# New instruction orders for the first two units, and a finer wait ahead of two ScalarE operations

**Profiler page.** One profiled execution on the slowest core, in us unless ns is written; L12 is line 12 of the kernel. 1 busy time (PEld: TensorE's weight loads), 2 busy tenths in 40 slices (PEclk: granted clock), 3 DMA queues, 4 the chain that ended last, 5 costly groups with the idle time before them and its releaser, 6 DMA issues.

```text
span 1027.1 us, 16241 instructions
## 1 busy us (share of the span) xinstructions
PE 954.8 (93%) x6304; PEld 866.9 (84%) x6304; DVE 636.3 (62%) x1084; ACT 561.8 (55%) x897; POOL 37.3 (4%) x76
## 2 busy tenths in 40 slices
PE   0589797998999999999999999999999999999998
PEld 0478796997999999989999999888888888888886
DVE  6888697876968778688644576544434454454443
ACT  8668567567578677686543575334233243243322
POOL 0301001000010010010100000000000000000000
PEclk9859899898999999999999999999999999999999
DMA  6755617337265073190440352001001010010000
GB/s 197 183 187 92 128 66 93 125 55 127 66 78 150 11 103 126 31 151 11 56 81 2 101 169 67 19 0 62 1 20 43 1 62 1 0 62 1 31 1 32
DMA packets 35683, 71.69 MB, mean 70 GB/s; under 512 B 4208, under 2 KB 20720, under 8 KB 35568
## 3 DMA queue, kind: packets, MB, share of 16 engines
q1 hardware_dynamic: 32304, 60.90, 23.1%
q0 software_dynamic: 3264, 9.44, 6.8%
HBM read 42.01 MB, written 9.44 MB: 50 GB/s over the span
## 4 chain that ended last, share of the span: by engine, by line
PE 75%; DMA 8%; DVE 5%; ACT 4%; issue 4%; SPq 1%; POOL 1%; ACTq 0%; DVEq 0%; POOLq 0%
PE acc L1130 11%; PE hps L1110 11%; PE acc L1132 11%; PE acc L1131 11%; PE hps L1112 11%; PE hps L1111 11%; DMA kT<-kq 5%; PE aps L1061 4%; PE aps L1090 3%; PE aps L1083 2%; DMA qT<-t_a 2%; ACT L656 1%; POOL kT L628 1%; PE aps L1065 1%; DMA sides<-sides_dram 1%
## 5 line engine op out<-in xcount | busy, mean ns | idle before, releaser
L760 ACT ACTIVATE sp<-hps 128x512 f32<-128x512 f32 x96 | 57.5, 599 | 221.9 <-PE hps L1112 221.9
L970 DVE SCALAR_TENSOR_TENSOR sp<-hps,sp 128x384 f32<-128x384 f32 (+1 forms) x224 | 136.3, 608 | 51.7 <-ACT sp L753 42.6
L981 DVE TENSOR_SCALAR gh<-sp 128x512 fp32r<-128x512 f32 x96 | 41.0, 427 | 202.3 <-PE acc L1132 202.3
L1130 PE MATMUL acc<-gh,wb_h 128*128 128x384 f32 x384 | 135.9, 354 | 2.9 <-DVE gl L988 2.5
L1132 PE MATMUL acc<-gh,wb_l 128*128 128x384 f32 x384 | 130.1, 339 | 0.0
L1131 PE MATMUL acc<-gl,wb_h 128*128 128x384 f32 x384 | 130.0, 339 | 0.0
L1130 PE MATMUL acc<-gh,wa_h 128*128 128x512 f32 x288 | 112.0, 389 | 0.0
L1131 PE MATMUL acc<-gl,wa_h 128*128 128x512 f32 x288 | 112.0, 389 | 0.0
L1132 PE MATMUL acc<-gh,wa_l 128*128 128x512 f32 x288 | 112.0, 389 | 0.0
L1061 PE MATMUL aps<-qT,kT 96*128 96x128 f32 x384 | 60.0, 310 | 55.7 <-DMA qT<-qq 35.7
L1061 PEld LDWEIGHTS aps<-qT,kT 96*128 96x128 f32 x384 | 57.2, 222 | 57.8 <-issue 57.5
(11 more groups left out here) (131 smaller groups left out, 2029.0 us busy)
## 6 DMA issues: line engine op xcount, KB each, us to landing
stage<-w_in_dram SPq DMA_DIRECT2D x16, 384.0 KB, 3.9
stage<-w_out_dram SPq DMA_DIRECT2D x16, 384.0 KB, 3.4
vs<-v_in_dram SPq DMA_DIRECT2D x24, 224.0 KB, 2.8
qq<-qT_in_dram SPq DMA_DIRECT2D x8, 576.0 KB, 4.2
kq<-kT_in_dram SPq DMA_DIRECT2D x8, 576.0 KB, 6.2
y<-y_sb SPq DMA_DIRECT2D x24, 192.0 KB, 5.9
x_in<-y SPq DMA_DIRECT2D x6, 768.0 KB, 5.2
out_dram<-y_sb SPq DMA_DIRECT2D x18, 256.0 KB, 2.3
```

Source lines behind the costliest of these rows:

```text
L970: V.scalar_tensor_tensor(whole, hps[g % 3][:, 0:width(u)], 0.0, whole, ALU.max, ALU.add).then_inc(g_sum, 1)
L1130: MM(ps, w_h[:, f, d, :], gh[:, g % 2, 0:n], start=f == 0, stop=False)
```

**Starting point.**

| | before |
|---|---|
| time, median of 3 (lowest to highest) | 1027.68 us (1026.73 to 1027.96) |
| the profiled execution, its span | 1028.85 us, 1027.1 us |
| mean granted clock of TensorE | 0.973 |
| TensorE busy | 954.8 us (93%) |
| VectorE, ScalarE busy | 636.3 us (62%), 561.8 us (55%) |
| TensorE's first S product, first H block | 35.66 us, 70.73 us |
| blocks P.2 and H.6 begin (clock 1.00 in 80 to 90 us) | 88.06 us, 89.62 us |

**Task.**

```python
mag = np.sqrt(a_re * a_re + a_im * a_im)
scale = np.minimum(mag, 0.999) / (mag + 1e-06)
a_re_n, a_im_n = (a_re * scale, a_im * scale)
for t in range(S):
    new_re = ar * S_re - ai * S_im
    new_im = ar * S_im + ai * S_re
    kv = np.einsum('bhd,bhe->bhde', k[:, :, t], v[:, :, t])
    S_re, S_im = (new_re + kv, new_im)
    y[:, :, t] = np.einsum('bhd,bhde->bhe', q[:, :, t], S_re)
...
h = x @ w_in                      
g = np.maximum(h, 0.0) + np.log1p(np.exp(-np.abs(h)))
x = g @ w_out
...
h = x @ w_in
g = np.where(h > 0.0, h, alpha * (np.exp(np.minimum(h, 0.0)) - 1.0))
out = g @ w_out
```

**Modification.** The written lists now reach to the end of unit 1, 32 steps, and are in another order. The tables for the later units have new values, `stores` and `move` can stand in the lists, and the table's loops begin at `FIRST_STEPS`. Of the next unit's `abs_re`, the wait for all 23 VectorE operations of the unit before is cut to a wait for its `qc` and `kc`, and `ln_re` waits for `qs` and `ks`.

```diff
@@ -97,8 +97,11 @@
 PREP_ACT = {"abs_re": -2.0, "ln_re": -1.5, "inv_re": -1.0, "sq_re": 0.5, "sq_im": 1.0, "atan": 2.0, "ln_w": 3.0, "inv_mag": 4.5,
             "ln_eps": 5.0, "exp_up": 8.5, "exp_down": 9.0, "abs_turn": 10.0, "cos": 10.5, "sin": 10.51}
 
-PREP_START = {2: (4.0, 0.45), 3: (19.0, 0.7), 4: (32.0, 0.75), 5: (47.0, 0.95)}
-CHUNK_START = {2: (20.0, 2.4), 3: (32.5, 3.5), 4: (48.5, 3.5), 5: (65.5, 3.6)}
+FIRST_UNITS = 2
+FIRST_STEPS = FIRST_UNITS * FT
+
+PREP_START = {3: (18.5, 0.55), 4: (34.5, 0.65), 5: (48.0, 1.0), 6: (62.5, 0.9)}
+CHUNK_START = {3: (35.5, 3.0), 4: (49.5, 3.8), 5: (65.0, 3.8), 6: (81.5, 3.8)}
 ITEMS = {("S", 0): 0.0, ("S", 1): 0.14, ("T", 0): 0.27, ("T", 1): 0.41, ("Y", 0): 0.59, ("G", 0): 0.77}
 
 
...
-sq.0 r.0 t.0 mc.0 s.0 r.1 t.1 lscan.0 s.1 sgn.0 clamp.0 h1.0 lcarry.0 least.0 bad.0 h2.0 sq.1 pscan.0 sq.2 mc.1 sgn.1 wrap1.0 qd.0
-wrap2.0 r.2 pcarry.0 t.2 kd.0 h1.1 s.2 mc.2 lscan.1 h2.1 kc.0 sgn.2 qc.0 ks.0 pscan.1 clamp.1 qs.0 h1.2 wrap1.1 lcarry.1 least.1
-bad.1 wrap2.1 h2.2 qd.1 pcarry.1 kd.1 lscan.2 pscan.2 clamp.2 kc.1 lcarry.2 least.2 bad.2 qc.1 W wrap1.2 S0.0 S1.0 flag.0 qs.1
...
+sq.0 mc.0 r.0 t.0 s.0 lscan.0 sq.1 clamp.0 sgn.0 h1.0 lcarry.0 least.0 bad.0 h2.0 qd.0 pscan.0 mc.1 wrap1.0 kd.0 wrap2.0 sq.2 r.1
+pcarry.0 t.1 mc.2 lscan.1 s.1 clamp.1 qc.0 kc.0 sgn.1 ks.0 qs.0 h1.1 r.2 lcarry.1 least.1 bad.1 t.2 h2.1 s.2 pscan.1 sgn.2 wrap1.1
+qd.1 wrap2.1 kd.1 pcarry.1 lscan.2 h1.2 clamp.2 qc.1 lcarry.2 least.2 bad.2 kc.1 h2.2 S0.0 S1.0 flag.0 qd.2 ks.1 qs.1 pscan.2 kd.2
+wrap1.2 wrap2.2 pcarry.2 Y0.0 W qc.2 kc.2 W G0.0 qs.2 ks.2 S0.1 S1.1 flag.1 W W sq.3 r.3 mc.3 Y0.1 t.3 G0.1 s.3 S0.2 flag.2 S1.2
+lscan.3 sgn.3 clamp.3 h1.3 Y0.2 lcarry.3 least.3 bad.3 G0.2 h2.3 pscan.3 kd.3 add.0 wrap1.3 hi.0 wrap2.3 lo.0 pcarry.3 add.1 add.2
+W hi.1 hi.2 lo.1 qd.3 kc.3 lo.2 W qc.3 add.3 hi.3 W lo.3 add.4 W add.5 hi.4 W lo.4 W hi.5 W add.6 lo.5 ks.3 hi.6 qs.3 lo.6 add.7
+hi.7 sq.4 add.8 lo.7 W hi.8 r.4 lo.8 add.9 mc.4 hi.9 t.4 lo.9 add.10 s.4 add.11 hi.10 W lo.10 sgn.4 W h1.4 S0.3 flag.3 S1.3
+lscan.4 add.12 hi.11 W W G0.3 Y0.3 h2.4 S0.4 clamp.4 lo.11 lcarry.4 least.4 bad.4 S1.4 pscan.4 hi.12 wrap1.4 lo.12 Y0.4 wrap2.4
+G0.4 kd.4 pcarry.4 S0.5 S1.5 add.13 add.14 hi.13 hi.14 lo.13 lo.14 add.15 Y0.5 kc.4 hi.15 lo.15 qd.4 qc.4 add.16 qs.4 hi.16 lo.16
+add.17 ks.4 add.18 hi.17 lo.17 r.5 hi.18 lo.18 add.19 hi.19 sq.5 lo.19 t.5 add.20 mc.5 hi.20 add.21 lo.20 hi.21 s.5 lscan.5 add.22
+clamp.5 S0.6 flag.4 sgn.5 S1.6 lcarry.5 least.5 bad.5 lo.21 h1.5 hi.22 h2.5 Y0.6 G0.6 add.23 lo.22 kd.5 S0.7 S1.7 pscan.5 wrap1.5
+wrap2.5 pcarry.5 Y0.7 hi.23 lo.23 G0.7 add.24 hi.24 S0.8 kc.5 S1.8 ks.5 add.25 lo.24 hi.25 Y0.8 lo.25 add.26 add.27 hi.26 lo.26
...
+sq_re.0 abs_re.0 sq_im.0 ln_re.0 ln_w.0 inv_re.0 sq_re.1 inv_mag.0 ln_eps.0 sq_im.1 TRIG atan.0 EXP exp_up.0 abs_re.1 exp_down.0
+ln_re.1 ln_w.1 abs_re.2 sq_re.2 ln_re.2 sq_im.2 inv_re.1 inv_mag.1 ln_w.2 ln_eps.1 abs_turn.0 TRIG cos.0 atan.1 sin.0 EXP inv_re.2
+inv_mag.2 exp_up.1 ln_eps.2 exp_down.1 TRIG atan.2 W abs_turn.1 cos.1 EXP exp_up.2 exp_down.2 TRIG sin.1 W T0.0 W W W Y0.0 T1.0
+abs_turn.2 cos.2 sin.2 abs_re.3 W EXP ln_re.3 sq_re.3 T0.1 sq_im.3 inv_re.3 T1.1 ln_w.3 Y0.1 inv_mag.3 ln_eps.3 TRIG atan.3 T0.2 W
...
 FIRST_PE = """
-S0.0 S1.0 T0.0 T1.0 Y0.0 G0.0 S0.1 S1.1 T0.1 T1.1 Y0.1 G0.1 S0.2 S1.2 T0.2 T1.2 Y0.2 H.0 H.1 H.2 H.3 H.4 P.0 H.5 G0.2 P.1 P.2 H.6
-P.3 H.7 P.4 H.8 H.9 P.5 H.10 P.6 S0.3 P.7 S1.3 H.11 T0.3 T1.3 Y0.3 G0.3 H.12 P.8 S0.4 H.13 S1.4 P.9 T0.4 P.10 T1.4 Y0.4 H.14 P.11
-G0.4 S0.5 S1.5 P.12 Y0.5 H.15 H.16 P.13 P.14 P.15 H.17 H.18
+S0.0 S1.0 T0.0 T1.0 Y0.0 G0.0 S0.1 S1.1 T0.1 T1.1 Y0.1 G0.1 S0.2 S1.2 T0.2 T1.2 Y0.2 G0.2 H.0 H.1 H.2 H.3 P.0 H.4 P.1 H.5 P.2 H.6
+P.3 H.7 P.4 H.8 P.5 H.9 P.6 H.10 P.7 H.11 P.8 H.12 P.9 H.13 S0.3 S1.3 T0.3 H.14 T1.3 Y0.3 G0.3 H.15 S0.4 S1.4 T0.4 P.10 T1.4 Y0.4
+P.11 G0.4 S0.5 S1.5 P.12 Y0.5 P.13 H.16 P.14 P.15 H.17 H.18 P.16 H.19 H.20 P.17 H.21 P.18 H.22 P.19 H.23 P.20 H.24 S0.6 S1.6 T0.6
+H.25 T1.6 Y0.6 G0.6 P.21 S0.7 S1.7 P.22 T0.7 T1.7 Y0.7 G0.7 H.26 S0.8 S1.8 T0.8 P.23 T1.8 Y0.8 H.27 P.24 H.28 P.25 H.29 P.26 H.30
+P.27 H.31 P.28 H.32 P.29 P.30 P.31 H.33 H.34 G0.8
 """.split()
 
 FIRST_SP = """
-W qk.0 W const v.0 v.1 v.2 W W a.1 W qc.0 qs.0 qc.1 W qs.1 general.0 v.3 qc.2 W qs.2 general.1 qk.1 W v.4 W a.2 general.2 W W W W
-W v.5 qc.3 W qs.3 qk.2 W general.3 v.6 general.4 v.7 general.5 v.8
+W qk.0 W const v.0 v.1 v.2 W W W qc.0 qs.0 a.1 qc.1 general.0 qs.1 W qc.2 v.3 W qs.2 general.1 W qk.1 v.4 W general.2 W a.2 v.5 W
+W qc.3 W W qs.3 W W qk.2 a.3 general.3 v.6 general.4 v.7 general.5 v.8 qc.4 qs.4 stores.0 qk.3 general.6 v.9 general.7 v.10
+general.8 v.11
 """.split()
 
...
@@ -667,10 +682,12 @@
                     else:
                         act.wait_ge(a_loaded, 32 * (u + 1))
                         for before in passes_of(u - 1):
-                            act.wait_ge(prep[before], len(DVE_OPS))
+                            act.wait_ge(prep[before], max(dve_n(part, before) for part in ("qc", "kc")))
                     last = A(z, a_r, ACT.Abs)
                 elif what == "ln_re":
                     acted("abs_re")
+                    for before in passes_of(u - 1) if u > 0 else ():
+                        act.wait_ge(prep[before], max(dve_n(part, before) for part in ("qs", "ks")))
                     last = A(x, z, ACT.Ln, bias=tiny[:, 0:1])
                 elif what == "inv_re":
                     acted("ln_re")
...
```

More of the change, by code:

```diff
@@ L125, in chunk_times @@
     times = []
-    for u in range(2, NU):
+    for u in range(FIRST_UNITS + 1, NU):
         start, each = CHUNK_START.get(u, (FT * (u - 1) + 2.0, 3.67))
@@ L142 @@
 FIRST_DVE = """
-sq.0 r.0 t.0 mc.0 s.0 r.1 t.1 lscan.0 s.1 sgn.0 clamp.0 h1.0 lcarry.0 least.0 bad.0 h2.0 sq.1 pscan.0 sq.2 mc.1 sgn.1 wrap1.0 qd.0
-wrap2.0 r.2 pcarry.0 t.2 kd.0 h1.1 s.2 mc.2 lscan.1 h2.1 kc.0 sgn.2 qc.0 ks.0 pscan.1 clamp.1 qs.0 h1.2 wrap1.1 lcarry.1 least.1
-bad.1 wrap2.1 h2.2 qd.1 pcarry.1 kd.1 lscan.2 pscan.2 clamp.2 kc.1 lcarry.2 least.2 bad.2 qc.1 W wrap1.2 S0.0 S1.0 flag.0 qs.1
-ks.1 wrap2.2 qd.2 pcarry.2 kd.2 W kc.2 Y0.0 G0.0 ks.2 qc.2 W qs.2 W S0.1 S1.1 flag.1 W r.3 sq.3 t.3 mc.3 Y0.1 s.3 G0.1 W S0.2
@@ L147 @@
[L147 to L150, removed]
@@ L151 @@
-least.4 bad.4 wrap2.4 add.13 Y0.5 add.14 hi.13 pcarry.4 hi.14 lo.13 kd.4 lo.14 add.15 add.16 hi.15 lo.15 hi.16 lo.16 kc.4 ks.4
-add.17
+sq.0 mc.0 r.0 t.0 s.0 lscan.0 sq.1 clamp.0 sgn.0 h1.0 lcarry.0 least.0 bad.0 h2.0 qd.0 pscan.0 mc.1 wrap1.0 kd.0 wrap2.0 sq.2 r.1
+pcarry.0 t.1 mc.2 lscan.1 s.1 clamp.1 qc.0 kc.0 sgn.1 ks.0 qs.0 h1.1 r.2 lcarry.1 least.1 bad.1 t.2 h2.1 s.2 pscan.1 sgn.2 wrap1.1
+qd.1 wrap2.1 kd.1 pcarry.1 lscan.2 h1.2 clamp.2 qc.1 lcarry.2 least.2 bad.2 kc.1 h2.2 S0.0 S1.0 flag.0 qd.2 ks.1 qs.1 pscan.2 kd.2
@@ L153 @@
+wrap2.5 pcarry.5 Y0.7 hi.23 lo.23 G0.7 add.24 hi.24 S0.8 kc.5 S1.8 ks.5 add.25 lo.24 hi.25 Y0.8 lo.25 add.26 add.27 hi.26 lo.26
+hi.27 lo.27 qd.5 qc.5 add.28 hi.28 add.29 hi.29 lo.28 add.30 lo.29 add.31 hi.30 lo.30 hi.31 lo.31 add.32 hi.32 lo.32 add.33 G0.8
 """.split()
 FIRST_ACT = """
-abs_re.0 sq_re.0 ln_re.0 sq_im.0 inv_re.0 abs_re.1 ln_w.0 ln_re.1 inv_re.1 inv_mag.0 ln_eps.0 TRIG atan.0 sq_re.2 sq_re.1 sq_im.2
-atan.1 sq_im.1 abs_re.2 EXP ln_w.1 ln_re.2 exp_up.0 ln_w.2 inv_re.2 exp_down.0 inv_mag.1 ln_eps.1 abs_turn.0 TRIG cos.0 atan.2 W
@@ L158 @@
[L158 to L161, removed]
@@ L162 @@
-sq_re.4 sp1.8 sq_im.4 sp2.8 sp3.8 W sp1.9 sp2.9 ln_w.4 sp3.9 W T0.3 sp1.10 T1.3 sp2.10 W sp3.10 sp1.11 sp2.11 Y0.3 sp3.11
-inv_mag.4 sp1.12 ln_eps.4 sp2.12 TRIG atan.4 EXP sp3.12 sp1.13 T0.4 Y0.4 sp2.13 sp3.13 sp1.14 T1.4 sp2.14 sp3.14 exp_up.4
-exp_down.4 Y0.5 sp1.15 sp2.15 sp3.15 sp1.16 sp2.16 sp3.16 abs_turn.4 TRIG cos.4 sin.4 sp1.17 EXP sp2.17 sp3.17
+sq_re.0 abs_re.0 sq_im.0 ln_re.0 ln_w.0 inv_re.0 sq_re.1 inv_mag.0 ln_eps.0 sq_im.1 TRIG atan.0 EXP exp_up.0 abs_re.1 exp_down.0
+ln_re.1 ln_w.1 abs_re.2 sq_re.2 ln_re.2 sq_im.2 inv_re.1 inv_mag.1 ln_w.2 ln_eps.1 abs_turn.0 TRIG cos.0 atan.1 sin.0 EXP inv_re.2
@@ new lines @@
+inv_mag.2 exp_up.1 ln_eps.2 exp_down.1 TRIG atan.2 W abs_turn.1 cos.1 EXP exp_up.2 exp_down.2 TRIG sin.1 W T0.0 W W W Y0.0 T1.0
+abs_turn.2 cos.2 sin.2 abs_re.3 W EXP ln_re.3 sq_re.3 T0.1 sq_im.3 inv_re.3 T1.1 ln_w.3 Y0.1 inv_mag.3 ln_eps.3 TRIG atan.3 T0.2 W
+T1.2 Y0.2 EXP exp_up.3 W exp_down.3 W sp1.0 sp2.0 sp3.0 sp1.1 sp2.1 sp3.1 sp1.2 sp2.2 sp3.2 abs_turn.3 TRIG cos.3 sin.3 sp1.3 EXP
+sp2.3 sp3.3 sp1.4 sp2.4 sp3.4 sp1.5 W sp2.5 sp3.5 sp1.6 sp2.6 sp3.6 W sp1.7 sq_im.4 abs_re.4 W sp2.7 sp3.7 sq_re.4 sp1.8 sp2.8
@@ new lines @@
+ln_re.4 sp3.8 sp1.9 inv_re.4 sp2.9 sp3.9 sp1.10 ln_w.4 W sp2.10 sp3.10 sp1.11 inv_mag.4 sp2.11 sp3.11 TRIG atan.4 W sp1.12 EXP
+sp2.12 ln_eps.4 sp3.12 W T0.3 T1.3 W Y0.3 sp1.13 exp_up.4 T0.4 sp2.13 sp3.13 Y0.4 sp1.14 T1.4 sp2.14 exp_down.4 sp3.14 sp1.15
+sp2.15 sp3.15 abs_turn.4 TRIG cos.4 Y0.5 sin.4 sp1.16 EXP sp2.16 sp3.16 abs_re.5 move.0 sp1.17 sp2.17 sp3.17 sp1.18 sp2.18 sp3.18
```

(21 more changed lines are left out.)

**Estimate beforehand.** The prediction took TensorE to bound the kernel from about 70 us on, busy 954.8 of 1027.1 us. Its sum, 25 - 8 - 3 + 1 = 15 us gained, gave 1012 us, range 1001 to 1027.

**Outcome.** Change in run time: -1.6%.

| | before | after |
|---|---|---|
| time, median | 1027.82 us (1026.73 to 1028.55, 4 runs) | 1010.9 us (1010.37 to 1011.77, 4 runs) |
| ratio to before | | 0.9836, 95% interval 0.9824 to 0.9848 |
| span of the profiled execution | 1027.1 us | 1010.0 us |
| mean granted clock | 0.973 | 0.985 |
| TensorE busy | 954.8 us | 949.6 us |

The kernel is 16.9 us faster. Lines of the changed kernel have numbers about 19 higher: S products are L1080 (L1061 before), T L1084, Y L1109, G L1102, H L1129 to L1131, P L1149 to L1151.

The account below looks back on a forecast made before the run.

Parts of the forecast that it names:

- First stop: TensorE idle 6.3 us ahead of 114.1 us; six more H and P blocks ahead of S0.3, 9.3 us of work, cover it.
- Second stop: TensorE idle about 5.6 us ahead of 179.8 us; unit 2's first S moves about 4.5 us later in work.
- Third stop: TensorE idle 4.8 us for kT near 245 us, clock cost 2.6 us; unit 3's S goes three steps later.
- the 25 us: Worth of TensorE's three stops before the change: 16.7 us of idle time and about 9 us of clock.
- The start: Finer waits and the later load of a_1 may bring the first S (35.66) some 1 to 2 us forward.
- TensorE's work after 300 us stays: Claim that no arithmetic is removed and TensorE's work after 300 us is unchanged; no size given.
- The 8 us set aside: Part of the 25 us taken to remain as shorter waits, 8 us subtracted from the gain.
- Thinner fillers: Fewer H and P blocks between unit 1's chunks, each waiting for evacuations of two banks: 3 us taken back.
- The rival: Late split or preparation step stops TensorE in units 1 and 2, clock lowers, time near 1036 us; slower 0.18.

**Why the prediction was right, and where single steps were not.**

**Main cause.** The kernel became 16.9 us faster (1027.8 to 1010.9 us) mainly because TensorE no longer runs dry ahead of the first S products of units 1 and 2: idle stops of 6.3 and 5.6 us went, with the low clock behind them. It now has more feed-forward blocks to do before it asks for the next unit's q and k, and their transfers land earlier. The changed kernel with the old start took 1016.6 us, so 11.3 us come from what was changed behind the start and 5.7 us from the new start. With unit 1's first S products put back by six blocks the changed kernel took 1021.3 us (10.3 us more), with unit 2's put back by three blocks 1016.0 us (5.1 us more, in four executions between 1011.6 and 1018.8). No run has both, so these losses are not to be added up. The new table values of the later units are a needed part: with those of units 4 to 6 put back the kernel took 1032.7 us. What the finer waits are worth by themselves was not measured, as the new order cannot run without them.

- **First stop, "six more blocks, 9.3 us, cover the 6.3 us".** The stop went and the blocks were needed, but they did not make TensorE ask later: it asks at 107.8 us in both kernels, with 24 blocks done and not 18. It had the time for six more because it was ahead: its first H block began 5.4 us sooner, a G product of 1.3 us was done by then that the kernel before had still to do, and the clock was 1.00 in 70 to 80 us and not 0.66, some 3 us. What moved was the landing, which the forecast had not in its sum: it came 10 us earlier (103.9 against 113.9 us), as the `qT` transfers left in two groups 11 us apart and not within 6 us, and took 9.2 and 8.0 us each at the median, against 11.4 and 13.6. With the earlier landing but without the six blocks TensorE asked at 99.0 us and the stop was 6.7 us, which shows that the blocks were needed; that the old landing at 113.9 us would have left a stop of some 6 us even with them is only worked out (113.9 less 107.8).
- **Second stop, 5.6 us.** Right: 0 us after. TensorE asks 12.1 us earlier than before (162.2 against 174.3), and the transfers land 18.5 us earlier (161.2 against 179.6), so they have 1 us to spare. From unit 1's first H block to unit 2's TensorE won 13.0 us: its idle time fell from 8.0 to 1.6 us, the low clock of 0.70 in 180 to 190 went (3.0 us), and some 3 us are work that the new order leaves for later. That is about 10 us in equal work, against 8.6 forecast. One reading behind it was wrong: `ks.4` does not move ahead. It stood ahead of `add.17` and stands behind it now, and its data are in the last group to land, 6 us behind q's.
- **Third stop, 4.8 us and its clock, counted among the 25 us.** Wrong: it stayed, 4.5 us, with the clock at 0.83 in those 20 us. Chunk 8's G product now stands last in the written lists, at 212.8 us. SyncE works its list in order and waits for that product (33.1 us) to load v for chunk 11, so the cosine part of unit 3's q, ready on VectorE at 198.0 us, leaves at 216.3; VectorE makes the sine part only behind the same product, at 216.3; all has landed at 229.6, when TensorE had asked at 225.3. With the G product put early on TensorE and VectorE the cosine part left at 206.0 us, but the product itself waited 2.6 us for ScalarE at a clock of 0.66, the blocks behind it came up to 8 us later, and the kernel took 1011.2 us, no less. So the stop is not one late transfer: the sine part, which VectorE makes behind the whole of its written list, still came at 222.8 us, and the early product made another stop. The Trainium skill, "DMA: Bandwidth & Descriptors", section "Anatomy of one DMA — SWDGE (gpsimd) path", says that DMA engines do not wait on semaphores, the issuing sequencer does ahead of the dispatch; the trace agrees: the DMA engines were idle (share 0.00 in 200 to 210 us) while the transfer of q, whose data VectorE had finished at 198.0 us, stood behind the load of v in SyncE's list.
- **The start, "1 to 2 us forward".** Too small. The first S product came 4.6 us earlier (31.05 against 35.66) and the first H block 5.4 us earlier (65.31 against 70.73). In the changed kernel the new start is worth 5.7 us; in the kernel before, on its own, only 1.4 us, which its interval does not tell from none. Which of its moves brings the first S product forward was not run apart.
- **"TensorE's work after 300 us stays".** True of the work and not of the waits. The lead in equal work was 24.1 us at unit 2's first H block, 23.9 at unit 3's, 13.6 at unit 5's and 17.1 at the end. The 10.3 us between units 3 and 5 went in two new waits and the low clock behind them (0.91 and 0.92 in 280 to 320 us, 0.91 in 360 to 380, where the kernel before had 1.00). One is of 2.6 us for unit 4's transfers, the other of 3.1 us for `acc`: ScalarE's Square of unit 6 stood 2.7 us on a transfer into `kT` out of the tile that it writes, and the copy that empties `acc` stands behind it in the list. The 8 us set aside for "shorter waits that remain" happened to be near what was given back (7.0 us), so that the total came near is in part luck: the third stop (7.4 us, counted as won and not won) and the start (3 to 4 us more than thought) are errors of opposite sign.
- **"Thinner fillers, 3 us back".** About right: T products of units 1 and 2 wait 3.0 us in all for VectorE, where the kernel before waited 0.2. Against that TensorE's waits for VectorE's `sp` and `gl` fell from 4.8 to 3.5 us, counted from the first H block on.
- **The rival, 1036 us by late splits.** It did not come with the change. A stop of a similar kind, though not in units 1 and 2 and by an early preparation step, came with only the table values of units 4 to 6 put back: ScalarE stood 8.3 us on a load in the middle of its list, TensorE 9.3 us behind it and 6.9 us more at unit 4's first S product, and the kernel took 1032.7 us.

**What to carry to other kernels.**

When an engine waits for transfers, look both at when it asks and at when they land: a few blocks of other work ahead of the asking were worth 5 to 10 us here although the transfers had become earlier too. A stop of 6.7 us cost 10.3 and one of 3.9 us some 5, and the clock was low behind both, so count a stop with the stretch that follows. Before you move an operation to a "harmless" place, follow what else its engine, and the in-order list of the engine that issues transfers, will hold up; and expect part of a lead to be given back at places that had a few microseconds of slack.

**What the runs showed of the hardware.**

- A stop of 6.7 us in TensorE, with unit 1's S products put back, cost 10.3 us. The clock was 0.63, 0.86 and 0.83 in the three stretches of 10 us from 100 us on, between its two levels of 1.2 and 2.4 GHz, where the changed kernel has 1.00, 0.83 and 1.00. With unit 2's put back a stop of 3.9 us was followed by 0.66 over 10 us.
- The turning transfers that SyncE and GpSimd issue slow each other down: the second `qT` group took 13.6 us each to land (median) when all four groups left within 8.4 us (91.9 to 100.3), and 8.0 us when it left apart from the first. With a load of v but no weights on the way it was the same: 15.9 us when all four left within 6.3 us (from 274.7 us in the changed kernel), and 4.9 us for a `qT` group that left alone (from 347.0 us). That agrees with the Trainium skill, "DMA: Bandwidth & Descriptors", section "Issuing engines are not separate DMA queues", by which the queues of different issuing engines run on the same DMA engines.
- Single lists interact: the same new start was worth 5.7 us in one kernel and 1.4 us in another, with the same first H block (65.3 and 65.7 us).
